# Classes of the routed rows counted and ranked with matmuls instead of a vector scan, in a two-layer expert kernel

### Which function is being tuned?

```python
# x: (4, 3584, 192); weight: (8, 7); 14336 rows in all; 8 experts, 32 slots, hidden width 1024
out = np.einsum('hk,bskhg->bshg', softmax(weight), x_unf)          # 7 taps, one set for each of 8 heads
logits = x @ phi; slot_out[e] = relu(slot_input[e] @ w1[e]) @ w2[e]
x2 = softmax(logits, 1) @ slot_out                                 # the soft mixture
noisy_logits = x2 @ w_gate + np.log1p(np.exp(x2 @ w_noise)) * noise
top2 = np.argpartition(-noisy_logits, 2, axis=1)[:, :2]
for e in range(E):
    for k in range(2):
        mask = top2[:, k] == e
        h = np.maximum(x2[mask] @ w1[e], 0.0)
        out[mask] += top2_w[mask, k, None] * (h @ w2[e])
```

### What was edited?

The scan that ranked the rows within a class, the additions of the class offsets and the reduction over classes on VectorE are replaced. One-hots `oh` are made in four parts. TensorE counts each class per t (28 matmuls against a column of ones, into bank 7), sums the counts over t, and accumulates in banks 0 to 6 for each class and row: the rows before it in its column (`tri16`), the counts of the columns before it (28 matmuls with `tri16[0:T, 0:T]`), and 128 times the first block of its class. VectorE multiplies the seven banks by `oh` and adds up the classes by halving. The last two of the eight `a3` matrices come after that in TensorE's stream, and the exponential of the gates and its reciprocal come earlier. Small PSUM results move to bank 7. The table's bank starts from a tile that holds -1 where the row numbers lie, so that the subtraction of 1 goes away; the experts' ids are written before the table is read; and at the head of the block loop a block's turned weights are copied right after its own split and not after three splits.

Shapes of the new tiles: `c_all` 128x28x112, `tri16` and `ones16` 128x128, `col16` 112x28, `first16` 1x28, all fp16.

```diff
@@ -115,15 +115,20 @@
-        c_minus = sb("c_minus", [P, NCL], F16)
-        keep = sb("keep", [P, NCL, T], F16)
+        c_all = sb("c_all", [P, NCL, T], F16)
+        tri16 = sb("tri16", [P, P], F16)
+        ones16 = sb("ones16", [P, P], F16)
+        row128 = sb("row128", [1, P], F16)
+        col16 = sb("col16", [T, NCL], F16)
+        first16 = sb("first16", [1, NCL], F16)
+        base_row = sb("base_row", [1, P + 2 * NB], F16)
...
@@ -457,7 +464,7 @@
-            step(g.iota(c_minus[:, :], pattern=[[1, NCL]], base=-99, channel_multiplier=0,
+            step(g.iota(c_all[:, :, :], pattern=[[1, NCL], [0, T]], base=-99, channel_multiplier=0,
-            step(g.memset(keep[:, :, :], 1.0))
-            step(g.memset(keep[:, :, 0:1], 0.0))
+            step(g.tensor_copy(tri16[:, :], tri[:, :]))
+            step(g.memset(ones16[:, :], 1.0))
+            step(g.memset(row128[:, :], float(P)))
+            step(g.memset(base_row[:, 0:P], 1.0))
+            step(g.memset(base_row[:, P:], 0.0))
+            step(g.memset(base_row[:, P + NB:P + NB + FP], -1.0))
...
@@ -615,12 +626,15 @@
             act.wait_ge(z_w, 1)
             a.activation(gc[:, :, :], gb[:, :, :], ACT.Ln).then_inc(z_ln, 1)
             a_high(0)
-            for e in range(1, E):
+            for e in range(1, E - 2):
                 a_high(e)
                 a_low(e - 1)
-                if e == E - 2:
-                    act.wait_ge(m_diff, 1)
-                    a.activation(gm[:, 2, :], gm[:, 2, :], ACT.Exp).then_inc(m_exp, 1)
+            act.wait_ge(m_diff, 1)
+            a.activation(gm[:, 2, :], gm[:, 2, :], ACT.Exp).then_inc(m_exp, 1)
+            a_low(E - 3)
+            a_high(E - 2)
+            a_high(E - 1)
+            a_low(E - 2)
             a_low(E - 1)
 
             def hot_times_p(g, par):
@@ -912,14 +926,17 @@
             for k in range(2):
                 step(v.tensor_tensor(pr[:, 5 + k, :], pr[:, k, :], pr[:, 1 - k, :], ALU.is_lt))
 
-            step(v.tensor_tensor(oh[:, :, :], c_minus[:, :].unsqueeze(2).to_broadcast([P, NCL, T]),
-                                 cls.unsqueeze(1).to_broadcast([P, NCL, T]), ALU.is_equal))
-            step(v.tensor_tensor_scan(rank[:, :, :].rearrange("p c t -> p (c t)"),
-                                      keep[:, :, :].rearrange("p c t -> p (c t)"),
-                                      oh[:, :, :].rearrange("p c t -> p (c t)"), 0.0, ALU.mult, ALU.add))
-            v.tensor_copy(cnt[:, 0, :], rank[:, :, T - 1:T].rearrange("p c o -> p (c o)")).then_inc(cnt_ready, 1)
-            dve.wait_ge(off_ps, 1)
-            step(v.tensor_copy(cnt[:, 1:3, :].rearrange("p a e -> p (a e)"), ps[:, 6, 0:2 * NCL]))
+            part = NCL // 4
+            for k in range(4):
+                v.tensor_tensor(oh[:, part * k:part * (k + 1), :], c_all[:, part * k:part * (k + 1), :],
+                                cls.unsqueeze(1).to_broadcast([P, part, T]), ALU.is_equal).then_inc(oh_ready, 1)
+            dve.wait_ge(m_exp, 1)
+            step(v.tensor_scalar(gm[:, 3, :], gm[:, 2, :], 1.0, EPS, ALU.add, ALU.add))
+            v.reciprocal(gm[:, 3, :], gm[:, 3, :]).then_inc(gate_inv, 1)
+            dve.wait_ge(col_ps, 1)
+            v.tensor_copy(col16[:, :], ps[0:T, 7, 0:NCL]).then_inc(col_ready, 1)
+            dve.wait_ge(sum_ps, 1)
+            step(v.tensor_copy(cnt[:, 2, :], ps[:, 7, NS:NS + NCL]))
             cnt_i = cnt[:, 18:20, :].bitcast(I32)
             step(v.tensor_scalar(cnt[:, 3, :], cnt[:, 2, :], P - 1.0, None, ALU.add))
             step(v.tensor_copy(cnt_i, cnt[:, 2:4, :]))
@@ -928,35 +945,36 @@
             for r in range(2):
                 step(v.tensor_tensor_scan(cnt[:, 6 + r, :], ones[:, 0:NCL], cnt[:, 4 + r, :], 0.0, ALU.mult, ALU.add))
             step(v.tensor_tensor(cnt[:, 8:10, :], cnt[:, 6:8, :], cnt[:, 4:6, :], ALU.subtract))
+            v.tensor_copy(first16[:, :], cnt[0:1, 9, :]).then_inc(first_ready, 1)
             step(v.tensor_scalar(cnt[:, 10:12, :], cnt[:, 6:10:2, :], float(FP), None, ALU.min))
             step(v.tensor_tensor(cnt[:, 12, :], cnt[:, 10, :], cnt[:, 11, :], ALU.subtract))
             step(v.tensor_tensor(cnt[:, 13, :], cnt[:, 5, :], cnt[:, 4, :], ALU.subtract))
             step(v.tensor_tensor(cnt[:, 14:16, :], cnt[:, 7:10:2, :], cnt[:, 10:12, :], ALU.subtract))
             v.scalar_tensor_tensor(cnt[:, 16, :], cnt[:, 12, :], -float(P), cnt[:, 2, :], ALU.mult, ALU.add
                                    ).then_inc(starts_ready, 1)
-            step(v.scalar_tensor_tensor(cnt[:, 17, :], cnt[:, 9, :], float(P), cnt[:, 1, :], ALU.mult, ALU.add))
-            step(v.tensor_scalar(cnt[:, 17, :], cnt[:, 17, :], -1.0, None, ALU.add))
-
-            step(v.tensor_tensor(rank[:, :, :], rank[:, :, :], cnt[:, 17, :].unsqueeze(2).to_broadcast([P, NCL, T]),
-                                 ALU.add))
-            step(v.tensor_tensor(rank[:, :, :], rank[:, :, :], oh[:, :, :], ALU.mult))
+
+            for k in range(NCL // 4):
+                dve.wait_ge(rank_ps, k + 1)
+                v.tensor_tensor(rank[:, 4 * k:4 * k + 4, :], ps[:, k, 0:4 * T].rearrange("p (c t) -> p c t", c=4),
+                                oh[:, 4 * k:4 * k + 4, :], ALU.mult).then_inc(rank_used, 1)
             dve.wait_ge(starts_ps, 1)
-            step(v.tensor_copy(ctr[:, :, :].rearrange("p a q -> p (a q)"), ps[0:NCL, 5, :]))
-            v.tensor_copy(cls_col[:, 6:8], ps[0:NCL, 7, 0:2 * P].rearrange("p (a q) -> p a q", a=2)[:, :, 0]
-                          ).then_inc(sums_ready, 1)
+            step(v.tensor_copy(ctr[:, :, :], ps[0:NCL, 7, 450:454].unsqueeze(2).to_broadcast([NCL, 4, P])))
+            v.tensor_copy(cls_col[:, 6:8], ps[0:NCL, 7, 454:456]).then_inc(sums_ready, 1)
             v.tensor_scalar(past[:, 0:FP], col_iota[0:NCL, 0:FP], ctr[:, 0, 0:1], None, ALU.is_ge).then_inc(past_ready, 1)
             v.tensor_scalar(past[:, FP:], col_iota[0:NCL, FP:], ctr[:, 1, 0:1], None, ALU.is_ge).then_inc(past_ready, 1)
-            step(v.tensor_reduce(pos_f, rank[:, :, :].rearrange("p c t -> p t c"), AX.X, ALU.add))
+            dve.wait_ge(rank_used, NCL // 4)
+            step(v.tensor_tensor(rank[:, 0:14, :], rank[:, 0:14, :], rank[:, 14:28, :], ALU.add))
+            step(v.tensor_tensor(rank[:, 0:7, :], rank[:, 0:7, :], rank[:, 7:14, :], ALU.add))
+            step(v.tensor_tensor(rank[:, 0:3, :], rank[:, 0:3, :], rank[:, 3:6, :], ALU.add))
+            step(v.tensor_tensor(rank[:, 0:2, :], rank[:, 0:2, :], rank[:, 2:7:4, :], ALU.add))
+            step(v.tensor_tensor(pos_f, rank[:, 0, :], rank[:, 1, :], ALU.add))
             step(v.tensor_copy(pos_i[:, 0, :], pos_f))
             step(v.tensor_scalar(pos_i[:, 1, :], pos_i[:, 0, :], P - 1, None, ALU.bitwise_and))
             step(v.tensor_scalar(pos_i[:, 0, :], pos_i[:, 0, :], 7, None, ALU.arith_shift_right))
             step(v.tensor_copy(pos_h[:, :, :], pos_i[:, :, :]))
             dve.wait_ge(cell_ps, 1)
-            step(v.tensor_tensor(cell_of[:, :, :], ps[:, 4, 0:FP + LC].unsqueeze(2).to_broadcast([P, FP + LC, HH]),
+            step(v.tensor_tensor(cell_of[:, :, :], ps[:, 7, 64:64 + FP + LC].unsqueeze(2).to_broadcast([P, FP + LC, HH]),
                                  col_iota[:, :].unsqueeze(2).to_broadcast([P, FP + LC, HH]), ALU.add))
-            dve.wait_ge(m_exp, 1)
-            step(v.tensor_scalar(gm[:, 3, :], gm[:, 2, :], 1.0, EPS, ALU.add, ALU.add))
-            v.reciprocal(gm[:, 3, :], gm[:, 3, :]).then_inc(gate_inv, 1)
 
             def hots(g, par):
 
@@ -980,20 +998,20 @@
             with dve.Fori(1, T // HG // 2) as i:
                 for par in range(2):
                     hots(i * 2 + par, par)
-            dve.wait_ge(tab_ps, 1)
-            step(v.tensor_copy(tab[:, :, :].rearrange("p a b -> p (a b)"), ps[:, 6, 0:2 * NB]))
-            step(v.scalar_tensor_tensor(id_f[:, 0:FP], tab[:, 0, 0:FP], float(T), tab[:, 1, 0:FP], ALU.mult, ALU.add))
-            step(v.tensor_scalar(id_f[:, 0:FP], id_f[:, 0:FP], -1.0, None, ALU.add))
-            row_s = row_id[:, PRE:].rearrange("p (s x) -> p s x", x=2)
-            v.tensor_copy(row_id[:, 0:PRE], id_f[:, 0:PRE]).then_inc(tab_ready, 1)
-            v.tensor_copy(row_s[:, :, 0], id_f[:, PRE:FP]).then_inc(tab_ready, 1)
-            eid_p = ps[0:1, 4, 256:256 + 2 * FP].rearrange("p (k b) -> p k b", k=2)
+            eid_p = ps[0:1, 7, 208:208 + 2 * FP].rearrange("p (k b) -> p k b", k=2)
             eid_s = eid[:, 2 * PRE:].rearrange("p (s x) -> p s x", x=3)
             dve.wait_ge(sums_ps, 1)
             step(v.tensor_copy(cls_col[:, 8:12], ps[0:NCL, 7, 444:448]))
             for k in range(2):
                 v.tensor_scalar(eid[:, k:2 * PRE:2], eid_p[:, k, 0:PRE], float(k), None, ALU.add).then_inc(eid_ready, 1)
                 v.tensor_scalar(eid_s[:, :, k], eid_p[:, k, PRE:], float(k), None, ALU.add).then_inc(eid_ready, 1)
+            row_s = row_id[:, PRE:].rearrange("p (s x) -> p s x", x=2)
```

(66 more changed lines are left out.)

### Where does the old version spend its time?

One profiled execution on the slowest core, in us unless ns is written; L12 is line 12 of the kernel. 1 busy time (PEld: TensorE's weight loads), 2 busy tenths in 40 slices (PEclk: granted clock), 3 DMA queues, 4 the chain that ended last, 5 costly groups with the idle time before them and its releaser, 6 DMA issues.

```text
span 983.8 us, 25920 instructions
## 1 busy us (share of the span) xinstructions
PE 908.2 (92%) x7869; PEld 723.5 (74%) x7870; DVE 644.5 (66%) x1371; ACT 473.5 (48%) x975; POOL 340.1 (35%) x358
## 2 busy tenths in 40 slices
PE   6999989995799396999999999999999999999995
PEld 5999979991463144788777777777777777777774
DVE  3232352446458995989877777777777777777773
ACT  2222221221125153555566666666666666666662
POOL 5000000001000203334355555555546656656652
PEclk9999999996769587999999999999999999999998
DMA  8447787787633012333333434333334444444441
GB/s 237 129 145 226 195 249 209 269 274 188 196 85 87 0 79 80 92 98 93 103 110 113 113 108 113 112 109 112 110 113 112 113 112 109 113 112 109 113 114 31
DMA packets 75147, 127.49 MB, mean 130 GB/s; under 512 B 10540, under 2 KB 43772, under 8 KB 73176
## 3 DMA queue, kind: packets, MB, share of 16 engines
q1 hardware_dynamic: 58936, 108.78, 37.4%
q0 software_dynamic: 15248, 17.49, 8.7%
q10 hardware_dynamic: 912, 0.52, 0.2%
HBM read 63.49 MB, written 16.86 MB: 82 GB/s over the span
## 4 chain that ended last, share of the span: by engine, by line
PE 90%; DVE 4%; DMA 3%; issue 1%; POOL 1%; SPq 0%; ACT 0%; PEldq 0%; DVEq 0%; POOLq 0%
PE ps L1408 31%; PE ps L1412 16%; PE ps L1387 11%; PE ps L1162 10%; PE ps L1211 4%; PE ps L1213 4%; PE ps L1325 3%; PE ps L1155 3%; PE ps L1362 2%; PE ps L1377 1%; DMA gate_room<-in_moe_w 1%; PE ps L1305 1%; PE ps L1246 1%; DMA a_room<-in_moe_w 1%; PE ps L1441 1%
## 5 line engine op out<-in xcount | busy, mean ns | idle before, releaser
L1408 PE MATMUL ps<-w2hl,x_ring 128*128 x1888 | 346.8, 327 | 0.0
L1096 DVE SCALAR_TENSOR_TENSOR x_ring<-ps,x_ring 128x512 f16<-128x512 f32 x472 | 303.8, 685 | 14.0 <-ACT x_ring L641 7.7
L641 ACT ACTIVATE x_ring<-ps 128x512 f16<-128x512 f32 x472 | 256.1, 594 | 105.2 <-PE ps L1387 102.5
L1408 PEld LDWEIGHTS ps<-w2hl,x_ring 128*128 128x128 f16 x1888 | 174.9, 98 | 92.8 <-issue 1.0
L511 POOL DMA_INDIRECT stage<-pay_rows,row_id x151 | 147.4, 976 | 253.8 <-PE ps L1387 198.8
L1412 PE MATMUL ps<-w2hl,x_ring 128*128 x1888 | 195.0, 247 | 0.6 <-DVE x_ring L1096 0.6
L521 POOL DMA_INDIRECT out_rows<-x_ring,row_id x151 | 169.8, 1124 | 60.1 <-issue 45.1
L1412 PEld LDWEIGHTS ps<-w2hl,x_ring 128*128 128x128 f16 x1888 | 163.4, 98 | 31.7 <-DVE x_ring L1096 1.0
L1387 PE MATMUL ps<-c,x_ring 96*128 96x128 f16 x1888 | 145.5, 220 | 2.5 <-DVE c L1089 2.5
L1387 PEld LDWEIGHTS ps<-c,x_ring 96*128 96x128 f16 x1888 | 122.5, 98 | 2.7 <-issue 2.6
L647 ACT ACTIVATE x_ring<-ps,scl 128x192 f32<-128x192 f32 x151 | 63.7, 422 | 118.5 <-PE ps L1412 118.5
(11 more groups left out here) (292 smaller groups left out, 677.1 us busy)
## 6 DMA issues: line engine op xcount, KB each, us to landing
x_ring<-a_room SPq DMA_DIRECT2D x236, 192.0 KB
x_ring<-in_x SPq DMA_DIRECT2D x14, 1536.0 KB, 6.8
stage<-in_moe_w SPq DMA_DIRECT2D x26, 768.0 KB, 9.3
a_room<-in_moe_w SPq DMA_DIRECT2D x12, 768.0 KB, 11.2
gate_room<-in_moe_w SPq DMA_DIRECT2D x8, 768.0 KB, 11.0
stage<-pay_rows,row_id POOLq DMA_INDIRECT x151, 2.8
out_rows<-x_ring,row_id POOLq DMA_INDIRECT x151, 2.3
pay_rows<-x_ring SPq DMA_DIRECT2D x1, 1904.0 KB, 5.9
```

The lines of the kernel that those rows point to most:

```text
L641: a.activation(hh[:, m % 2, 4 * half:4 * half + 4, :].rearrange("p j q -> p (j q)"), ps[:, 2 + 2 * (m % 2) + half, :], ACT.Relu).then_inc( ...
L1096: last = v.scalar_tensor_tensor(hl[:, m % 2, 4 * half:4 * half + 4, :].rearrange("p j q -> p (j q)"), ps[:, 2 + 2 * (m % 2) + half, :], 0. ...
L1408: t_.matmul(ps[:, 6 + b % 2, 0:2 * D], hh[:, m % 2, j, :], w, start=k == 0 and j == 0, stop=False)
```

### How fast was the old version?

| what | us |
|---|---|
| median of 3 runs | 993.04 |
| lowest, highest | 992.65, 996.11 |
| the profiled execution, its span | 985.58, 983.8 |
| TensorE busy | 908.2 (92%) |
| VectorE busy | 644.5 (66%) |
| ScalarE busy | 473.5 (48%) |
| VectorE, first class operation to first one-hot | 305.80 to 337.73 |
| TensorE, the 112 lookup matmuls | 340.10 to 369.62 |
| first instruction of the block loop's main matmuls | 378.71 |

### Did it help?

New time over old: 0.9952, so close to no change.

The kernel after takes 988.21 us (median of 5 runs, 987.89 to 991.08), the kernel before 993.04 us (991.38 to 996.11); the ratio is 0.9952, 95% interval 0.9934 to 0.9970. So the change gives 4 to 5 us, about 0.4%, and the forecast was 10.5.

What follows compares the result with a forecast made beforehand. VectorE was taken to set the end where the change acts. Lookups ending 8 us earlier, 0.5 us from the table path and about 2 from the copy's new place sum to 10.5 us: 982.5 us, range 978.5 to 987.5.

Steps and rivals of the forecast that it cites:

- VectorE's chain: From first class operation to first lookup one-hot: VectorE sets the end; the one-hots should start 9 us earlier, near 329.
- The class one-hots: On VectorE, at the rate of the later one-hots, 0.67 us for 1112 elements: 1.9 us instead of 3.4.
- the seven reads of PSUM: On VectorE, after the counting: reading the seven banks costs 0.5 us more than the product did.
- the halving adds: On VectorE, adding up the classes: 3,024 elements in 3.5 us where the reduction took 5.4.
- near 315: Counts need ScalarE's copies and TensorE's small matmuls: ready near 315 us instead of 318, VectorE at 309; 5.5 us back.
- The first lookup held back by 1 to 1.5 us: Before the lookups: last a3 matrix (3.6 us) and its copies end near 332, holding the first lookup behind VectorE.
- strongest way to slower: Added matmuls and two moved a3 matrices at half clock, in series with VectorE: about 995 us; slower given 0.02.
- The lookups at the old rate: TensorE's lookups run back to back at the old rate, ending near 361.7 instead of 369.6: 8 us.
- The shorter table path: On the table path, which the change shortens: gives 0.5 us.
- the early copy: Head of block loop: TensorE's first block waited 2.46 us for a copy behind three splits; new place gives about 2.
- The block loop, forecast to pass every gain on: The change doesn't touch the block loop, so what is gained before it should reach the end whole.

### Why was the prediction wrong?

The change made the kernel 4 to 5 us faster (0.9952, 0.9961 and 0.9959 of before in three comparisons) where 10.5 us were forecast, and 988.21 us lies 0.7 us above the range. The direction and the mechanism were right: VectorE's chain from the classes to the one-hots was the limit, and shortening it reached the block loop. Two things took the rest. The entry into the block loop moved 7.0 us and not 10.5, in the main because the moved work on the a3 matrices, one of its products taking 6.50 us at half clock instead of 3.60, held the first lookup back. And 2 to 3 of the 7.0 us were given back inside the loop.

**VectorE's chain, forecast 9 us shorter.** Measured 7.8: counted from the first of the a3 products, the first one-hot comes at 47.3 us where it came at 55.1. The class one-hots took 2.00 us (forecast 1.9), the seven reads of PSUM 3.80, the halving adds about 4.1 with the gaps (forecast 3.5). The sums arrived at 317.6 where "near 315" had been forecast, 0.9 us late once the later start of that execution (1.7 us) is taken off; they stand behind seven matmuls that took 2.80 us, at a granted clock of 0.56.

**The first lookup held back by 1 to 1.5 us. This is the step that failed.** It was held 6.3 us behind the first one-hot where it used to be 2.4, so by 3.9 us. The sum took 3.6 us for each of the two moved a3 matrices; the first took 6.50 us, at a granted clock of 0.50. The last one stands behind it, ScalarE's copies stand in a row behind the last one, and the first scaled one-hot stands behind them. At 3.60 us that product would have left a hold of 1.0 us (an estimate: 3.9 less the 2.9 us that it ran over), so the forecast had the row of copies about right and the clock wrong. Putting the first scaled one-hot and the first lookup ahead of the last copies, with the same work, brought the time to 0.9934 of before. It brought the entry 4.5 us nearer in one pair of traces, where 1.1 us came from a shorter product, and 2.9 us in another pair. Putting the two matrices back ahead of the counting brought the lookups only 0.9 us later, though VectorE was ready 5.2 us later: the move of the matrices was worth 1 us, since most of what it gave was lost in this wait.

The forecast named the half clock on these matrices as its strongest way to slower. It was real, but for one matrix and not two, and it cost about 3 us of the gain and not all of it. What brings the clock down at that point stays open: filling most of TensorE's rest ahead of it with small matmuls did not keep it up.

**The lookups at the old rate.** The forecast moved their end by as much as their start. They took 28.4 us and not 29.5, since GpSimd's work on the gates no longer runs beside the first groups (28.3 us also with the two matrices put back ahead of the counting, where VectorE had no head start). That gave back 1.1 us, a term that the sum did not have. They are bound by VectorE: the later groups come 1.9 to 2.0 us apart with the granted clock at 0.50 and 2.0 apart at 1.00.

**The shorter table path and the early copy, forecast 2.5 us.** From the last lookup to the first block it was 9.1 us and became 7.2: 1.9 us. In the time the early copy is worth more than it shows there: put alone on the kernel before it gave 2.7 us (0.9979 of before, interval 0.9963 to 0.9995), and taken out of the kernel after it cost 2.5 us. By these medians it is more than half of the measured result, from the smallest edit in the diff.

**The block loop, forecast to pass every gain on. This failed too.** With all of the change but the early copy the first block comes 6.3 us nearer and the kernel gains 2.2 us. The loops of the kernel after took 615.5 to 615.9 us in three executions. Those of before took 605.1 and 614.0, 612.7 with the early copy and 611.5 with idle matmuls added. That this difference belongs to the form of the loop is shown: with the block loop written out on three engines both kernels take 609.5 to 609.9 us in it, and the change is worth 6.45 us, nearly its whole 7.0. Why the loops cost more in the changed kernel is open. About half of the surplus of 1.5 us over the 614.0 lies near the start of each hardware loop. Counted from block to block, the second eight blocks of the first loop take 30.5 us against 30.1 in the kernel before, the first eight of the second loop 30.5 against 30.05, and both take 29.8 in both kernels written out. Two things were not tried: a shift of the code in smaller steps, and the waits from the loop's register without the jumps.

**The profile that the forecast rested on was a rare execution.** It took 985.58 us where the runs beside it lay between 991.4 and 996.1, and its loop 605.1 us where 611 to 614 are usual. The forecast started from the median and took stretches from the profile, so its sum didn't suffer. But it could have been seen: 7.5 us lay between the profiled execution and the median, almost as much as the forecast gain.

### What carries over to other kernels?

When work moves out of the way of the critical engine, price the wait for it where it lands: its clock there and the other engines' copies that stand in a row behind it, not only its own duration. Work that is needed last should stand last in every engine's stream; here reordering the streams of TensorE and ScalarE was worth about 3 us, at least as much as the counting itself. A long loop after the changed stretch doesn't pass on every microsecond, so measure its length apart in both kernels, and measure it in more than one execution. The same holds for a single stretch: part of what one pair of traces shows can be the clock of that execution.

### What did the runs show of the hardware?

One and the same program runs its block loop in different lengths, 605.1 and 614.0 us in two executions of the kernel before, with the granted clock at 1.00 in both from 385 to 978 us. In the longer one the semaphore updates of 143 of 236 groups of matmuls come over 0.5 us behind their recorded end, and the engines that wait for them go on as late (1.5 us in one case read row by row); in the shorter one none does.

Writing 120 of the 151 blocks (15 passes of two hardware loops of 8 blocks) out on three engines took 6.4 us off the loop (615.9 to 609.5). TensorE's trace shows no wait of more than 0.33 us in the middle of the looped one (470 to 940 us), and the written-out program fetches twice as much code (1.42 MB on the two instruction queues against 0.71 MB).

VectorE's 1112-element operations took 0.95 us while GpSimd worked beside them and 0.72 us afterwards, in the same execution of the kernel before.

In the kernel after, the granted clock fell to 0.50 at 314.4 us, near the end of a rest of 1.66 us; ahead of that stood a rest of 0.68 us and 28 one-column matmuls. It was back at 1.00 from 318 to 321 us, and at 0.50 again from 321.5 to 328 us, while TensorE had been busy without a rest from 320 us on. "TensorE: Matmul & The Clock Gate" of the Trainium skill, section "Why this matters for your kernels", tells to avoid rests of TensorE beyond a certain length between bursts of matmuls; here the clock fell behind rests of at most 1.66 us, and filling most of that one with matmuls of 56 columns did not keep it up (0.54 from 308 to 312 us).
